# First batch's loads in larger pieces with more buffers, and half of the value loads issued by ScalarE, in a windowed-attention and two-MLP kernel

**Profiler page.** The page is one execution under the profiler, slowest core; times in us unless marked ns, Lnnn a source line. Parts: engine busy times, 40 slices in busy tenths (PEclk is TensorE's granted clock), DMA queues, the critical chain, the costliest instruction groups (busy, mean ns, idle before and its releaser), DMA issues.

```text
span 582.5 us, 8896 instructions
## 1 busy us (share of the span) xinstructions
PE 530.7 (91%) x3432; PEld 431.3 (74%) x3432; DVE 216.7 (37%) x569; ACT 207.8 (36%) x418; POOL 222.5 (38%) x204
## 2 busy tenths in 40 slices
PE   2787357999999989999999999999899999899995
PEld 1576245887778868888888888888678888788884
DVE  2485633343444243232415313123555432521111
ACT  1374434554364532534435244331443220500000
POOL 4130633623444473947565584751153110000000
PEclk9997659999999998999999999999999999999999
DMA  8848727534214313223225322221264436334500
GB/s 182 195 117 213 151 52 190 150 100 123 73 37 145 109 37 109 72 76 107 73 73 180 110 77 86 91 73 72 98 227 164 180 128 245 134 127 161 212 24 36
DMA packets 87033, 70.04 MB, mean 120 GB/s; under 512 B 50896, under 2 KB 75472, under 8 KB 85072
## 3 DMA queue, kind: packets, MB, share of 16 engines
q1 hardware_dynamic: 86032, 66.34, 37.6%
q0 software_dynamic: 960, 3.15, 1.4%
HBM read 55.71 MB, written 12.58 MB: 117 GB/s over the span
## 4 chain that ended last, share of the span: by engine, by line
PE 79%; SPq 7%; POOL 4%; DVE 3%; DMA 3%; issue 2%; ACT 1%; DVEq 0%; POOLq 0%; ACTq 0%
PE bank L671 70%; PE bank L677 3%; SPq L250 3%; POOL vblk L399 2%; PE bank L721 2%; SPq L271 1%; PE bank L754 1%; PE bank L736 1%; DMA w_raw<-in_moe_w_ch 1%; DMA vblk<-in_v 1%; SPq L261 1%; DVE x L1098 1%; POOL w1s L414 1%; POOL w2s L416 1%; SPq L262 1%
## 5 line engine op out<-in xcount | busy, mean ns | idle before, releaser
L671 PE MATMUL bank<-xT,w1s 128*128 128x512 f32 x576 | 147.6, 402 | 3.3 <-POOL w2s L416 1.8
L671 PE MATMUL bank<-w2s,hs 128*128 128x512 f32 x576 | 142.3, 393 | 0.0
L671 PEld LDWEIGHTS bank<-xT,w1s 128*128 128x128 f32 x576 | 107.8, 192 | 26.6 <-POOL w2s L416 2.2
L414 POOL TENSOR_TENSOR w1s<-w_raw,w1s 128x512 fp32r<-128x512 f32 x48 | 62.3, 1297 | 162.7 <-ACT w2s L530 162.6
L671 PEld LDWEIGHTS bank<-w2s,hs 128*128 128x128 f32 x576 | 106.7, 188 | 22.1 <-DVE hs L1103 0.5
L671 PE MATMUL bank<-zs,tokT 128*128 128x512 f32 x432 | 103.6, 393 | 1.5 <-DVE zs L1181 1.5
L671 PEld LDWEIGHTS bank<-zs,tokT 128*128 128x128 f32 x432 | 80.0, 188 | 18.0 <-issue 1.9
L1103 DVE SCALAR_TENSOR_TENSOR hs<-bank,hs 128x512 fp32r<-128x512 f32 x48 | 33.1, 690 | 106.3 <-ACT hs L582 106.3
L582 ACT ACTIVATE hs<-bank 128x512 fp32r<-128x512 f32 x48 | 28.6, 596 | 108.0 <-PE bank L671 108.0
L416 POOL TENSOR_TENSOR w2s<-w_raw,w2s 128x512 fp32r<-128x512 f32 x48 | 62.6, 1305 | 0.0
L472 POOL DMA_DIRECT2D out<-y_out x12 | 6.8, 563 | 106.5 <-DVE y_out L1154 106.1
(11 more groups left out here) (80 smaller groups left out, 540.7 us busy)
## 6 DMA issues: line engine op xcount, KB each, us to landing
w_raw<-in_moe_w_ch SPq DMA_DIRECT2D x96, 256.0 KB, 2.9
tok_split<-tokT SPq DMA_DIRECT2D x6, 1536.0 KB, 7.4
tokT<-tok_split SPq DMA_DIRECT2D x6, 1536.0 KB, 6.6
k_nat<-in_k SPq DMA_DIRECT2D x16, 192.0 KB, 2.9
q_nat<-in_q SPq DMA_DIRECT2D x16, 192.0 KB, 3.2
vblk<-in_v SPq DMA_DIRECT2D x4, 768.0 KB, 7.4
out<-y_out POOLq DMA_DIRECT2D x12, 256.0 KB, 3.0
vwin<-in_v SPq DMA_DIRECT2D x16, 176.0 KB
```

Of the source, the lines that this page charges most:

```text
L414: pool.tensor_tensor(w1s[:, r % 2, 1], w_raw[:, r % 2, 0].rearrange("p (k n) -> p k n", k=KD), w1s[:, r % 2, 0].bitcast(F32), ALU.subtract)
L671: mm = pe.matmul(dst, lhs(a), rhs(b), start=first and i == 0, stop=last and i == 2)
```

**Timings so far.**

| | us |
|---|---|
| time, median of 3 runs (range) | 583.62 (581.24 to 587.48) |
| time of the profiled execution | 584.29 |
| its span | 582.5 |
| busy: PE / DVE / ACT / POOL | 530.7 / 216.7 / 207.8 / 222.5 |
| PE busy in 0 to 8 / 8 to 46 / 46 to 61 us | 1.19 / 26.78 / 12.70 |
| PE busy in 61 to 75 / 75 to 91 / 91 to 100 us | 3.29 / 10.57 / 6.80 |
| PE busy in 100 to 118 / 118 to 260 / 260 to 582 us | 17.71 / 139.35 / 312.26 |
| granted PE clock in 8 to 46 / 46 to 61 / 61 to 75 / 75 to 91 us, as a share of full | 0.98 / 0.82 / 0.52 / 0.68 |

**Computes.**

```python
# attention, per head
k_sum = k.reshape(B, H, 24, 32, D).max(axis=3)      # 24 blocks of 32 rows
v_sum = v.reshape(B, H, 24, 32, D).mean(axis=3)
scores = concat(window(q @ k.T), q @ k_sum.T + log(32))   # |i-j| < 16, other entries masked
attn = softmax(scores) @ concat(v, v_sum)
# MLP, d_model 512, hidden 2048
xn = (x - mean(x)) / sqrt(var(x) + 1e-6) * g_ln
x = x + relu(xn @ w_ch1) @ w_ch2
# mixing
theta = x @ w_theta
u = x + w_tok_r @ (x * cos(theta)) + w_tok_i @ (x * sin(theta))
out = u + relu(u @ w_ch)
```

**Patch.**

- q and k of a pair are read in two loads instead of four, with six consecutive rows of 64 elements on a partition (a piece of 384 elements instead of 64), into raw tiles with four slots. POOL copies them into the old tiles (`pair_heads`). The positions of a turned tile are then strided, and the evictions of ACT and DVE write them back in order. The block maxima are made once for a pair.
- The value tile has three slots, and `vblk` a second buffer. The values of the first head of a pair are loaded by SyncE; those of the second head are loaded by ACT for pairs 0 to 3 (three of them before anything else) and by SyncE for the later ones. ACT places all the block means.
- In the lead, pair 4 is turned three groups later, and group 15 in the first MLP step. The high halves of the first two weight slices are made in the lead; raw slices 2 and 3 are loaded ahead of more of the other loads.
- The layer norm's addition of 1e-6 goes from POOL to DVE.

```diff
+    vblk1 = at("vblk1", [4 * NBLK, BLOCK, DH], F32, XT + 65536)
+    vblks = [vblk0, vblk1, vblk0, vblk0]
+    qk_raw = [at("qk_raw0", [P, 2, 2, ST * DH], F32, 26112), at("qk_raw1", [P, 2, 2, ST * DH], F32, 26112 + 6144),
+              at("qk_raw2", [P, 2, 2, ST * DH], F32, XT + 16384), at("qk_raw3", [P, 2, 2, ST * DH], F32, XT + 16384 + 6144)]
...
-    q_rows = q.rearrange("b h (t p) d -> p t (b h) d", p=P)
+    q_rows = q.rearrange("b h (p t) d -> p (b h) (t d)", p=P)
     v_h = v.rearrange("b h s d -> (b h) s d")
-    k_rows = k.rearrange("b h (t p) d -> p t (b h) d", p=P)
+    k_rows = k.rearrange("b h (p t) d -> p (b h) (t d)", p=P)
...
+    def load_v(eng, i, hh):
+
+        if i >= 3:
+            eng.wait_ge(pv_done, GROUPS * (i - 2))
+        vh = v_h[2 * i + hh]
+        mid = vh[49:49 + TILE * (QT - 1), :].rearrange("(j r) d -> r j d", r=TILE)
+        dst = vwin[:, i % 3, :, hh, 0:DH]
+
+        eng.dma_start(dst[0:TILE, 1:QT], mid).then_inc(v_in[i % 3], 16)
+        eng.dma_start(dst[TILE:WCOLS, 0:QT - 1], mid[0:WCOLS - TILE]).then_inc(v_in[i % 3], 16)
+        eng.dma_start(dst[15:TILE, 0], vh[0:TILE - 15, :]).then_inc(v_in[i % 3], 16)
+        eng.dma_start(dst[TILE:TILE + 15, QT - 1], vh[S - 15:S, :]).then_inc(v_in[i % 3], 16)
+
...
-            def load_qk(i, slot):
-
-                if i >= 2:
-                    sp.wait_ge(qk_turned, GROUPS * (i - 1))
-                for nat, rows in ((k_nat, k_rows), (q_nat, q_rows)):
-                    for hh in range(2):
-                        sp.dma_start(nat[:, slot, :, hh], rows[:, :, 2 * i + hh, :]).then_inc(qk_in[slot], 16)
...
+            def load_qk(i):
+
+                if i >= 4:
+                    sp.wait_ge(paired, 2 * (i % 2 + 1) if i < 6 else 2 * (i - 1))
+                for a, rows in enumerate((k_rows, q_rows)):
+                    sp.dma_start(qk_raw[raw_slot(i)][:, a], rows[:, 2 * i:2 * i + 2, :]).then_inc(qk_in[raw_slot(i)], 16)
 
...
                 sp.dma_start(w_raw[:, slot, 1], w_ch2[bass.ds(f * P, P), :]).then_inc(w_in[slot], 16)
 
-            load_qk(0, 0)
+            load_qk(0)
+            load_qk(1)
             load_blocks(0)
-            load_qk(1, 1)
             sp.wait_ge(zeroed, 1)
-            load_v(0, 0)
-            load_v(1, 1)
-            load_qk(2, 0)
-            place_means(0, 0)
-            load_qk(3, 1)
-            place_means(1, 1)
+            load_v(sp, 0, 0)
+            load_qk(2)
             load_blocks(1)
-            load_v(2, 0)
-            place_means(2, 0)
-            load_qk(4, 0)
-            load_v(3, 1)
-            place_means(3, 1)
+            load_v(sp, 1, 0)
+            load_qk(3)
+            load_v(sp, 2, 0)
+            load_qk(4)
+            load_v(sp, 3, 0)
             load_w(0, 0)
             load_w(1, 1)
             sp.dma_start(g_row[:, :], g_ln.rearrange("(a n) -> a n", a=1).broadcast_to([P, D])).then_inc(g_in, 16)
+            load_qk(5)
             load_blocks(2)
-            load_v(4, 0)
-            load_qk(5, 1)
+            load_v(sp, 4, 0)
+            load_v(sp, 4, 1)
             load_w(2, 0)
-            place_means(4, 0)
-            for s in range(2 * FT):
-                if s >= 1:
-                    load_w(s + 2, s % 2)
-                if s == 0:
-                    load_v(5, 1)
-                    place_means(5, 1)
-                    load_qk(6, 0)
-                    load_blocks(3)
-                if s == 3:
-                    load_qk(7, 1)
+            load_v(sp, 5, 0)
+            load_v(sp, 5, 1)
+            load_w(3, 1)
+            load_v(sp, 6, 0)
+            load_v(sp, 6, 1)
+            load_qk(6)
+            load_blocks(3)
+            load_qk(7)
+            for s in range(2, 2 * FT):
+                load_w(s + 2, s % 2)
                 if s == 4:
-                    load_v(6, 0)
-                    place_means(6, 0)
-                if s == 7:
-                    load_v(7, 1)
-                    place_means(7, 1)
+                    load_v(sp, 7, 0)
...
+            def pair_heads(i):
+
+                pool.wait_ge(qk_in[raw_slot(i)], 32 * (1 if i < 4 else i // 2))
+                if i >= 2:
+                    pool.wait_ge(qk_turned, GROUPS * (i - 1))
+                for a, nat in enumerate((k_nat, q_nat)):
+                    pool.tensor_copy(nat[:, i % 2], qk_raw[raw_slot(i)][:, a].rearrange("p h (t d) -> p t h d", d=DH)).then_inc(paired, 1)
...
                 if n >= CT:
                     pool.wait_ge(ln_scaled, n - CT + 1)
-                pool.tensor_scalar(rstd[:, slot:slot + 1], ln_mv[:, slot, 1:2], 1e-6, None, ALU.add).then_inc(ln_eps, 1)
-                pool.wait_ge(ln_eps, n + 1)
-                pool.tensor_tensor(rstd[:, slot:slot + 1], rstd[:, slot:slot + 1], minus_half[:, :],
+                pool.tensor_tensor(rstd[:, slot:slot + 1], ln_mv[:, slot, 1:2], minus_half[:, :],
                                    ALU.pow).then_inc(ln_rstd, 1)
...
-            for n in range(2):
-                steps = block_means(n, n % 2, steps)
+            pair_heads(1)
+            steps = block_means(0, 0, 0)
+            pair_heads(2)
+            steps = block_means(1, 1, steps)
+            pair_heads(3)
+            pair_heads(4)
             w_low(0, 0)
             w_low(1, 1)
+            pair_heads(5)
             for n in range(CT):
                 ln_power(n)
             steps = block_means(2, 0, steps)
             for s in range(STEPS):
                 c, i, r = s // FT, s // BODY, s % BODY
+                if s == 0:
+                    pair_heads(6)
                 if c == 0 and s in LN_STEPS:
                     ln_power(LN_STEPS[s])
...
                     w_low(s + 2, (s + 2) % 4)
                 if s == 1:
...
+            def place_means(i):
+
+                act.wait_ge(vmean_done, i // 2 + 1)
+                if i >= 3:
+                    act.wait_ge(pv_done, GROUPS * (i - 2))
+                for hh in range(2):
+                    b = 2 * (i % 2) + hh
+                    src = vmean[b * NBLK:(b + 1) * NBLK, i // 2 % 2, :]
+                    act.dma_start(vwin[WCOLS:SCOLS, i % 3, :, hh, 0:DH],
...
-                act.activation(qT[:, i % 3, 2 * P * g:2 * P * (g + 1)], turn_banks(m)[0], ACT.Copy,
+                act.activation(qT[:, i % 3].rearrange("p (n t) -> p t n", t=ST)[:, 2 * g:2 * g + 2],
+                               turn_banks(m)[0].rearrange("p (t n) -> p t n", t=2), ACT.Copy,
                                scale=-SCALE).then_inc(q_kept, 1)
...
             def lead(m):
-                if m < TURNED:
+                if m < LEAD:
                     keep_q(m)
                 if LAG_P <= m < LEAD + LAG_P:
                     keep_p(m - LAG_P)
                 if LAG_S <= m < LEAD + LAG_S:
                     exponent(m - LAG_S)
+                if LEAD <= m and lead_turn(m) is not None:
+                    keep_q(lead_turn(m))
+                if m == LAG_V - 1:
+                    place_means(0)
+                    place_means(1)
+                if m == LAG_V + 3:
+                    load_v(act, 3, 1)
+                    place_means(2)
+                    place_means(3)
+                if m in (LEAD + 3, LEAD + 4):
+                    w_high(m - LEAD - 3, m - LEAD - 3)
...
+            act.wait_ge(zeroed, 1)
+            for i in range(3):
+                load_v(act, i, 1)
+            for m in range(LEAD + LAG_V):
                 lead(m)
-            w_high(0, 0)
-            w_high(1, 1)
             for n in range(CT):
                 ln_scale(n)
                 if n >= 1:
                     xT_high(n - 1, n - 1, 0)
             xT_high(CT - 1, CT - 1, 0)
+            place_means(4)
+            place_means(5)
...
+                if s == 0:
+                    keep_q(TURNED)
...
+                if s == 4:
+                    place_means(6)
+                    place_means(7)
...
-                    pe.wait_ge(qk_in[i % 2], 64 * (i // 2 + 1))
+                    pe.wait_ge(paired, 2 * i + 2)
...
                     pe.wait_ge(attn_out, n)
+                    if n == LEAD:
+                        pe.wait_ge(k_kept, TURNED + 1)
...
             def lead(m):
-                if m < TURNED:
+                if m < LEAD:
...
+                if LEAD <= m and lead_turn(m) is not None:
+                    turn_qk(lead_turn(m))
...
+                if s == 0:
+                    turn_qk(TURNED)
...
-                k0 = KCOL0 + 2 * P * g
-                dve.tensor_copy(kT[:, i % 3, k0:k0 + 2 * P], turn_banks(m)[1]).then_inc(k_kept, 1)
-
-            def maximum(m):
-
-                i, g = m // GROUPS, m % GROUPS
-                dve.wait_ge(k_kept, m + 1)
+                kt = kT[:, i % 3, KCOL0:KCOL0 + S].rearrange("p (n t) -> p t n", t=ST)
+                dve.tensor_copy(kt[:, 2 * g:2 * g + 2], turn_banks(m)[1].rearrange("p (t n) -> p t n", t=2)).then_inc(k_kept, 1)
+                if g == GROUPS - 1:
+                    maximum(i)
```

(135 more changed lines are left out.)

**Estimate beforehand.** It took PE's waits for late inputs in the first 80 us, with no engine saturated, as the bound; 6 + 5 + 2 gained less near 3 lost leaves 10 us, 583.6 to 573.5 us, range 566.5 to 582.0.

**After the run.** The kernel now needs 2.6% more time.

| | before | after |
|---|---|---|
| time, median (range), us | 584.25 (581.24 to 587.48) | 600.02 (597.95 to 601.75) |
| ratio to before (95% interval) | 1 | 1.0261 (1.0215 to 1.0307) |
| span of the profiled execution, us | 582.5 | 598.9 |
| busy PE / DVE / ACT / POOL, us | 530.7 / 216.7 / 207.8 / 222.5 | 531.9 / 219.2 / 213.1 / 230.9 |

A forecast was written before the change was run, and what follows sets the result against it.

The forecast's parts named there:

- the price of ScalarE's issues: First 80 us: sixteen value issues at about 0.5 us and eight placements, about 15 us, some 7 in ScalarE's idle time.
- net loss near 3 us: First 80 us: ScalarE's issues that are not hidden, set partly against copies overlapping the same waits, cost near 3 us.
- the way to the other side: ScalarE blocks for the full 15 us, POOL's copies delay every pair by 3 more: 589 us; slower had chance 0.07.
- POOL's copies: Lead: two copies a pair, at most 1.9 us each; for the first pair up to 3 us added to the start.
- 6 of the 7.3 us for pairs 2 and 4: Lead: larger pieces and four raw buffers bring queries and keys earlier, giving back 6 us of PE's waits.
- 5 of the 6.64 us after the lead: After the lead: weight halves made earlier give back 5 us of PE's wait for the first normalised tile.
- 2 us for the weights of the fourth slice: Near 97 us: loading these weights before the loads that held them gives back 2 us of PE's 2.20 us loss.
- the net gain of 10 us: Whole kernel: gains of 6, 5 and 2 us less a net loss near 3, from 583.6 to 573.5 us.

**Why the prediction was wrong.**

It forecast 573.5 us, faster by 10; measured were 600.02 us, slower by 2.6% (2.2 to 3.1%).

**The main cause.** Two stops of ScalarE and of its queue make the whole slowdown. First, twelve value loads at the very beginning hold ScalarE for 16.6 us, and its first eviction of a turned q, on which PE's second turn (transpose of q and k) waits, starts at 19.86 us instead of 7.45; that turn comes at 20.54 us instead of 7.89. With these loads put back on SyncE the ratio to before falls from 1.026 to 1.008. Second, the block means of pair 2 are placed only after group 9, behind four more value loads and beside the first weights, and land 14.1 us after their issue, for which PE waits 5.68 us; ScalarE's issues there also cost PE a wait of 3.94 us. With this alone put right (placed three groups earlier, the four loads given to SyncE) the ratio falls to 1.010; with both, to 0.991. What the placement and the four loads are worth one by one no run shows.

**The step that failed: the price of ScalarE's issues.** The prediction took SyncE's 0.77 us for the first of four loads, made about 15 us of sixteen loads and eight placements together, and let 7 of them vanish in idle time; the 8 that remain it set against other waits, without a row for it, as a net loss near 3 us. The first twelve loads alone took 16.6 us, only the 5.5 us of it before 7.45 us were idle time, and PE's second turn was 12.65 us late. It had named this as the way to the other side, with ScalarE blocked for the full 15 us, POOL's copies late by 3 and 589 us as the time, and still set it too low. In these runs an issue had no fixed price. The same loads, with SyncE's queue held back meanwhile, took 6.7 us; cut to a seventh of the pieces they took 6.9 us; eight of them in the kernel before, where SyncE's pieces were as small, took 5.4 us, against 12.1 us for the first eight in the changed kernel. In the changed kernel ScalarE's queue moved nothing in 4 to 6 us, while SyncE's moved 306 packets; then it got about as many packets as SyncE's (71 and 69 in 8 to 10 us), but small ones (0.02 MB beside 0.41). In 4 to 6 us it moved 0.30 MB with SyncE held back, and 0.23 MB in the kernel before with eight loads. So its pieces drained slowly; that the queue then was full and stopped the engine fits all these runs, but none shows the queue's length or why it moved nothing before 6 us. By this reading two halves of the change collide: larger pieces on one queue, small ones issued by an engine that has evictions to do. Eight loads on ScalarE alone, in the kernel before, made it no slower (ratio 0.996).

The Trainium skill, "DMA: Bandwidth & Descriptors", section "Queues, rings and completion order", says that each DMA engine takes turns between the queue rows that have work, packet by packet. The counts from 6 to 14 us agree, with the profile's packets taken for the page's; 306 packets against none in 4 to 6 us do not. The same page, section "Issuing engines are not separate DMA queues", says that issuing from several engines only saves the time to initiate a DMA, "which is usually small relative to the DMA itself"; here the twelve issues took 16.6 us, and their pieces moved from 6 to about 26 us, so in this kernel the measurement decides against "small".

**What was not in the sum at all: the second stop.** The prediction charged the placements at 0.9 us each and did not follow when they would land. The issues were near that price (3.42 us for four); what cost was their place in the program, behind four value loads of 1,120 small pieces and in a burst of 2.8 MB of weights, layer-norm gains, q, k and blocks that SyncE issues at 49 to 53 us. The same mixture stands there: from 56 to 62 us ScalarE's queue got 412 packets with 0.10 MB beside SyncE's 752 with 1.58 MB. That this is what delayed the landing is argued; that the late placement and its loads cost 1.6% is shown.

**6 of the 7.3 us for pairs 2 and 4: the gain did not come.** The prediction expected larger pieces and more buffers to give back 6 of the 7.3 us that PE had waited for q of pairs 2 and 4. In the changed kernel PE waits for neither, but there ScalarE had made everything late. With both stops removed, PE waits 1.48 us for pair 2 again, now for POOL's copies, which stand behind the sums of the block means, and the first product with values starts at 28.34 us (27.64 before) and the last at 61.63 us (62.13 before): half a microsecond in the lead, not 6. In that trace 2.50 us went in an idle stretch of PE at 52.95 us that no row explains (1.63 us at the same place with the second stop alone removed). The block means still set the start of the products, with PE waiting 3.53 us for their placement, and the evictions of q and k, which now write with a stride, take about 0.62 us each instead of 0.38 and 0.42, so that the first turns follow each other at 1.82 us instead of 1.59.

**5 of the 6.64 us after the lead: wrong.** PE had waited 6.64 us for the first normalised tile, and the prediction expected 5 of them back because the weights' halves are made earlier. Moving the weights' high halves into the last groups brought POOL's low halves only from 1.04 to 1.48 us ahead of the end of the last product with values. Between that end and the first turn of the layer norm 8.3 us now pass instead of 6.64. Pair 4's last k waits 4.67 us for DVE, which is centring two tiles (3.34 us), and POOL's copies for pair 5 (2 us) stand ahead of its reciprocal roots. From the end of the last product with values to the first expert product it took 17.5 us before and 18.2 us after.

**2 us for the weights of the fourth slice: right only without the stops.** The prediction expected 2 us back near 97 us, where ScalarE had waited for a late weight slice. The first two MLP steps took 19.23 us before, 18.70 after, and 17.57 with both stops removed: 0.5 us came back in the changed kernel, 1.7 without the stops.

**POOL's copies: over-sized, but not free.** They were bounded by 1.9 us each (two are 3.8, where the sum says 3); in the lead they take 0.82 to 0.83 us, and PE's first turn came at 6.63 us instead of 6.33. They cost nothing more while ScalarE held everything up; with the twelve loads back on SyncE, PE waited 2.08 us for the copies of pair 2.

So the net gain of 10 us was near 5 at best (ratio 0.991 with both stops removed, of which the traces show 2.3 us by the third MLP step), and the net loss of 3 for ScalarE's work became near 20 for the two stops.

**What to carry to other kernels.**

A load issued by an engine that also computes can cost it far more than the median time of an issue: here 16.6 us for twelve loads, or 6.7 us for the same twelve, by what the other queue moved meanwhile. Count the pieces ahead of such an issue and the size of the pieces beside it. Keep loads in many small pieces off an engine whose next instruction is on the critical path, above all at the start, when the other queue is busy too; give them to an engine that does nothing else, as the run with the loads back on SyncE did. To issue them behind the first evictions is another way, which no run here tried. And for a small transfer that a product waits for, follow when it lands, not what its issue costs.

**What the runs showed of the hardware.**

- Two DMA queues, once both were served, shared the engines more nearly by packets than by bytes: 71 and 69 packets in 2 us with 0.41 and 0.02 MB moved; 505 and 511 where both were small; 1,030 and 926 in the kernel before with eight loads on ScalarE. It was no fixed rule: ScalarE's queue got none beside SyncE's 306 in 4 to 6 us of the changed kernel.
- While SyncE took 6.49 us to issue two q loads in the kernel before with eight loads on ScalarE (from 4.80 us), ScalarE's issues beside them took 0.37 to 1.15 us each, so there an issue that stood did not stop the other engine's issuing.
- The load of ScalarE's function table (1.28 us) runs at 0.72 us in the kernel before, while the engine waits for its first input; with loads issued ahead of it, it starts at 18.57 us, between the last issue and the first eviction, and adds its full length.
- Evicting 256 columns from PSUM with a write stride of 24 bytes took 0.62 us on ScalarE instead of 0.38, and 0.60 to 0.64 instead of 0.42 on DVE. The Trainium skill, "SBUF — State Buffer", section "Door 1: The DMA port swizzle", says that accesses keep full bandwidth while they fall into the same 16-byte line; the four times agree with that, and no run here separates the stride from the rest of the eviction.
